# A fused attention and two-layer kernel: the order of its prelude, with two of its subtractions moved to GpSimd

### Which function is being tuned?

```python
for c in range(nc):                       # 24 chunks of 32 queries, 32 heads-by-batch, head_dim 64
    k_full = concat([mem_k, k_ctx], axis=2)
    v_full = concat([mem_v, v_ctx], axis=2)
    scores = scale * matmul(q_c, k_full.T)
    scores = scores - max(scores, axis=-1)
    a = exp(scores)
    a = a / (sum(a, axis=-1) + 1e-09)
    out[:, :, chunk] = matmul(a, v_full)
x = out as (3072, 512)
h = x @ w_in                              # 512 x 2048
g = maximum(h, 0) + alpha * minimum(h, 0)
x = g @ w_out                             # 2048 x 512
h = x @ w_in2
g = h * (1 / (1 + exp(-1.702 * h)))
return g @ w_out2
```

### What does the change do?

The prelude's calls stand in another order on ScalarE, VectorE and TensorE. ScalarE makes the high parts of weight pieces 0 to 4 earlier among its work on the pairs. TensorE issues the scores of pairs 2 and 3 earlier, the parts of the first layer in another order, and 47 zero matmuls where there were 56. The value matmuls of the prelude write each head's output to its own half of the partitions over 384 columns, so that the eviction of a pair is two instructions over 64x384 on ScalarE and two on VectorE, where it was four over 64x192 on each. The maximum of the first two pairs is subtracted on GpSimd, with a semaphore of its own, and not on VectorE. The loads and all that follows the prelude are as they were.

```diff
--- before.py
+++ after.py
@@ -92,8 +92,7 @@
 W_RING = 4
 W_PIECE = 256
 
-LOWERED_BY_POOL = ()
-SCALED_BY_POOL = ()
+LOWERED_BY_POOL = (0, 1)
 
 
 def weights_at(i):
@@ -208,7 +207,7 @@
         w_hi_done, w_lo_done = sem("w_hi_done"), sem("w_lo_done")
 
         score_ready, masked, shifted = sem("score_ready"), sem("masked"), sem("shifted")
-        lowered, summed = sem("lowered"), sem("summed")
+        lowered, lowered_early, summed = sem("lowered"), sem("lowered_early"), sem("summed")
         exp_done, sum_guarded, inverted, probs_ready = (
             sem("exp_done"), sem("sum_guarded"), sem("inverted"), sem("probs_ready"))
         turned, pt_done = sem("turned"), sem("pt_done")
@@ -460,7 +459,8 @@
 
             for freed, count in ((g_used, G_FREE), (g_done, H_FREE), (g_lo_done, RAW_FREE), (y_stored, ONE_FREE),
                                  (y_taken, ONE_FREE), (unit_lo_done, ONE_FREE), (unit_stored, ONE_FREE),
-                                 (x_hi_done, KC), (x_lo_done, KC), (head_taken, PAIRS)):
+                                 (x_hi_done, KC), (x_lo_done, KC), (head_taken, PAIRS),
+                                 (lowered, len(LOWERED_BY_POOL))):
                 pool.sem_inc(freed, count)
             pool.memset(ident[:, :], 0.0).then_inc(ident_clear, 1)
             pool.wait_ge(ident_clear, 1)
@@ -468,26 +468,14 @@
                                pattern=[[-1, P]], channel_multiplier=1).then_inc(ident_ready, 1)
 
             def lower(n):
-                if n in LOWERED_BY_POOL:
-                    pool.wait_ge(shifted, n + 1)
-                    pool.tensor_tensor(by_row(n), by_row(n), each_row(pair_shift, n), ALU.add).then_inc(lowered, 1)
-
-            def scale(n):
-                if n in SCALED_BY_POOL:
-                    pool.wait_ge(inverted, n + 1)
-                    pool.tensor_tensor(by_row(n), by_row(n), each_row(pair_inv, n), ALU.mult).then_inc(probs_ready, 1)
+                pool.wait_ge(shifted, n + 1)
+                pool.tensor_tensor(by_row(n), by_row(n), each_row(pair_shift, n), ALU.add).then_inc(lowered_early, 1)
 
             lower(0)
             lower(1)
-            scale(0)
-            scale(1)
             split_weights(0)
-            lower(2)
             split_weights(1)
-            lower(3)
-            scale(2)
             split_weights(2)
-            scale(3)
             split_weights(3)
             split_weights(4)
 
@@ -580,8 +568,8 @@
                 act.wait_ge(w_loaded[i % W_RING], DMA * (i // W_RING + 1))
                 act.activation(w_hi[:, i % FB, :], w_ring[:, i % W_RING, :], ACT.Copy).then_inc(w_hi_done, 1)
 
-            def exponentials(n, p):
-                act.wait_ge(lowered, n + 1)
+            def exponentials(n, p, by_pool=False):
+                act.wait_ge(lowered_early if by_pool else lowered, n + 1)
                 act.activation(attn[:, p % 2], attn[:, p % 2], ACT.Exp).then_inc(exp_done, 1)
 
             def copy_turned(n, p, early=False):
@@ -595,9 +583,9 @@
             def take_early(n):
                 act.wait_ge(head_ready, n + 1)
                 for e in range(2):
-                    for b in range(2):
-                        last = act.activation(by_chunk(x_hi, n, e, b), by_head(early_bank[n % 2], e, b), ACT.Copy)
-                    last.then_inc(x_half_done, 1)
+                    half = slice(D * e, D * e + D)
+                    act.activation(x_hi[half, n, :], early_bank[n % 2][e][half, 0:TOK],
+                                   ACT.Copy).then_inc(x_half_done, 1)
 
             def take_pair(n, p, t):
                 act.wait_ge(head_ready, n + 1)
@@ -629,23 +617,23 @@
                     act.wait_ge(y_stored, ONE_FREE + DMA * KC * t)
                     act.activation(y_out[:, c, :], p_y[c][:, 0:TOK], ACT.Copy).then_inc(y_taken, 1)
 
-            exponentials(0, 0)
-            exponentials(1, 1)
+            exponentials(0, 0, by_pool=True)
             split_weights(0)
+            exponentials(1, 1, by_pool=True)
+            split_weights(1)
             copy_turned(0, 0, early=True)
             take_early(0)
+            exponentials(2, 2)
+            split_weights(2)
             copy_turned(1, 1, early=True)
             take_early(1)
-            split_weights(1)
-            exponentials(2, 2)
-            split_weights(2)
             exponentials(3, 3)
             split_weights(3)
             copy_turned(2, 2, early=True)
+            split_weights(4)
             take_early(2)
             copy_turned(3, 3, early=True)
             take_early(3)
-            split_weights(4)
             split_weights(5)
 
             def load_unit(u):
@@ -848,17 +836,15 @@
                                   ALU.add).then_inc(sum_guarded, 1)
                 dve.wait_ge(sum_guarded, n + 1)
                 dve.reciprocal(pair_inv[:, p % 2, :], pair_total[:, p % 2, :]).then_inc(inverted, 1)
-                if early and n in SCALED_BY_POOL:
-                    return
                 dve.wait_ge(inverted, n + 1)
                 dve.tensor_tensor(by_row(p), by_row(p), each_row(pair_inv, p), ALU.mult).then_inc(probs_ready, 1)
 
             def split_early(n):
                 for e in range(2):
+                    half = slice(D * e, D * e + D)
                     dve.wait_ge(x_half_done, 2 * n + e + 1)
-                    for b in range(2):
-                        last = dve.tensor_tensor(by_chunk(x_lo, n, e, b), by_head(early_bank[n % 2], e, b),
-                                                 by_chunk(x_hi, n, e, b), ALU.subtract)
+                    last = dve.tensor_tensor(x_lo[half, n, :], early_bank[n % 2][e][half, 0:TOK], x_hi[half, n, :],
+                                             ALU.subtract)
                 last.then_inc(x_part_done, 1)
 
             def split_x(t, chunks):
@@ -893,12 +879,12 @@
             mask_scores(0, 0, 0, early=True)
             mask_scores(1, 1, 0, early=True)
             normalise(0, 0, early=True)
+            mask_scores(2, 2, 0, early=True)
             normalise(1, 1, early=True)
             split_early(0)
-            mask_scores(2, 2, 0, early=True)
-            split_early(1)
             mask_scores(3, 3, 0, early=True)
             normalise(2, 2, early=True)
+            split_early(1)
             normalise(3, 3, early=True)
             split_early(2)
             split_early(3)
@@ -1140,11 +1126,13 @@
                 bank = early_bank[n % 2] if early else pair_bank
                 for c in range(CHUNKS):
                     b = c % 2
-                    cols = c // 2 * CHUNK
                     for e in range(2):
                         half = slice(D * e, D * e + D)
-                        last = pe.matmul(bank[e][D * b:D * b + D, cols:cols + CHUNK],
-                                         pair_raw[half, p, PV + c * D:PV + (c + 1) * D],
+                        if early:
+                            o = bank[e][half, c * CHUNK:(c + 1) * CHUNK]
+                        else:
+                            o = bank[e][D * b:D * b + D, c // 2 * CHUNK:(c // 2 + 1) * CHUNK]
+                        last = pe.matmul(o, pair_raw[half, p, PV + c * D:PV + (c + 1) * D],
                                          turned_of(p)[half, c * CHUNK:(c + 1) * CHUNK], start=True, stop=True)
                 last.then_inc(head_ready, 1)
 
@@ -1235,34 +1223,34 @@
                             gs_hi[:, j], gs_lo[:, j], down_done)
 
             pe.wait_ge(zeros_ready, 1)
-            keep_clock(12)
+            keep_clock(10)
             score(0, 0, early=True)
-            keep_clock(5)
+            keep_clock(4)
             score(1, 1, early=True)
             pe.wait_ge(ident_ready, 1)
-            keep_clock(14)
+            keep_clock(8)
+            score(2, 2, early=True)
+            keep_clock(6)
             turn(0, 0, early=True)
             keep_clock(3)
             values(0, 0, early=True)
-            keep_clock(3)
-            score(2, 2, early=True)
+            score(3, 3, early=True)
+            keep_clock(5)
             turn(1, 1, early=True)
             keep_clock(3)
             values(1, 1, early=True)
-            keep_clock(4)
+            keep_clock(8)
             up(0, 0, True, [0])
-            score(3, 3, early=True)
-            up(0, 0, True, [1])
-            keep_clock(12)
             up(0, 1, True, [0])
-            up(0, 1, True, [1])
             turn(2, 2, early=True)
             up(0, 2, True, [0])
             values(2, 2, early=True)
+            up(0, 0, True, [1])
+            up(0, 1, True, [1])
+            turn(3, 3, early=True)
             up(0, 2, True, [1])
-            turn(3, 3, early=True)
+            values(3, 3, early=True)
             up(0, 0, True, [2])
-            values(3, 3, early=True)
             up(0, 1, True, [2])
             up(0, 2, True, [2])
             up(0, 3, True, [0, 1, 2])
```

### Where does the old version spend its time?

One profiled execution on the slowest core, in us unless ns is written; L12 is line 12 of the kernel. 1 busy time (PEld: TensorE's weight loads), 2 busy tenths in 40 slices (PEclk: granted clock), 3 DMA queues, 4 the chain that ended last, 5 costly groups with the idle time before them and its releaser, 6 DMA issues.

```text
span 1093.4 us, 21039 instructions
## 1 busy us (share of the span) xinstructions
PE 1080.4 (99%) x8312; PEld 977.3 (89%) x8312; DVE 696.5 (64%) x1014; ACT 406.6 (37%) x682; POOL 411.7 (38%) x320
## 2 busy tenths in 40 slices
PE   8999999999999999999999999999999999999997
PEld 6899999999999999999999988888888888888886
DVE  6655554555555555535635254778987698797778
ACT  4443333333333333333333145344354244344330
POOL 3562333333243333323326223455333273334234
PEclk9899999999999999999999999999999999999999
DMA  6550534545426426323243076666777666676545
GB/s 260 213 198 4 184 124 159 181 153 186 162 88 224 143 96 225 123 74 139 103 145 116 1 269 190 193 198 196 261 221 251 192 193 192 193 245 218 168 141 172
DMA packets 80213, 185.82 MB, mean 170 GB/s; under 512 B 5376, under 2 KB 9472, under 8 KB 80128
## 3 DMA queue, kind: packets, MB, share of 16 engines
q1 hardware_dynamic: 62976, 146.83, 41.0%
q10 hardware_dynamic: 17152, 37.75, 9.4%
HBM read 142.61 MB, written 41.94 MB: 169 GB/s over the span
## 4 chain that ended last, share of the span: by engine, by line
PE 94%; DVE 3%; issue 2%; POOL 1%; ACT 1%; POOLq 0%; DVEq 0%; ACTq 0%
PE p_y L1185 8%; PE p_h L1167 8%; PE p_y L1187 8%; PE p_y L1186 8%; PE p_h L1169 8%; PE p_h L1168 8%; PE p_y L1196 6%; PE p_y L1195 6%; PE p_y L1197 6%; PE p_h L1196 3%; PE p_h L1197 3%; PE p_h L1195 3%; PE p_score L1196 2%; PE p_turn L1196 2%; PE p_score L1197 2%; PE p_turn L1197 2%
## 5 line engine op out<-in xcount | busy, mean ns | idle before, releaser
L549 POOL TENSOR_TENSOR gs_lo<-hidden,gs_hi 128x1024 fp32r<-128x1024 f32 x60 | 154.3, 2575 | 274.0 <-ACT gs_hi L749 274.0
L458 POOL TENSOR_TENSOR g_lo<-g_raw,g_hi 128x384 fp32r<-128x384 f32 x112 | 121.6, 1086 | 307.8 <-ACT g_hi L624 307.8
L875 DVE TENSOR_SCALAR g_raw<-p_h,alpha_sb 128x384 f32<-128x384 f32 x124 | 76.2, 615 | 212.4 <-PE p_h L1169 210.5
L1185 PE MATMUL p_y<-g_hi,w_hi 128*128 128x384 f32 x512 | 176.0, 344 | 0.1
L1187 PE MATMUL p_y<-g_hi,w_lo 128*128 128x384 f32 x512 | 171.5, 335 | 0.0
L1186 PE MATMUL p_y<-g_lo,w_hi 128*128 128x384 f32 x512 | 171.1, 334 | 0.0
L1167 PE MATMUL p_h<-x_hi,w_hi 128*128 128x384 f32 x496 | 169.7, 342 | 0.0
L1169 PE MATMUL p_h<-x_hi,w_lo 128*128 128x384 f32 x496 | 165.9, 335 | 0.0
L1168 PE MATMUL p_h<-x_lo,w_hi 128*128 128x384 f32 x496 | 165.8, 334 | 0.0
L624 ACT ACTIVATE g_hi<-g_raw 128x384 fp32r<-128x384 f32 x128 | 67.5, 527 | 261.1 <-DVE g_raw L877 260.9
L1195 PE MATMUL p_y<-gs_hi,down_ring 128*128 128x512 f32 x336 | 130.9, 390 | 1.0 <-DVE rest L986 1.0
(11 more groups left out here) (148 smaller groups left out, 2008.3 us busy)
## 6 DMA issues: line engine op xcount, KB each, us to landing
up_ring<-pairs SPq DMA_DIRECT2D x84, 512.0 KB, 4.3
down_ring<-pairs SPq DMA_DIRECT2D x84, 512.0 KB, 4.3
pair_raw<-pair_qkv SPq DMA_DIRECT2D x28, 960.0 KB, 6.1
pairs<-pair_split ACTq DMA_DIRECT2D x16, 1024.0 KB, 5.0
pairs<-pair_split ACTq DMA_DIRECT2D x16, 768.0 KB, 3.6
w_ring<-weights SPq DMA_DIRECT2D x16, 512.0 KB, 3.9
w_raw<-halves ACTq DMA_DIRECT2D x16, 512.0 KB, 6.8
x<-y_out SPq DMA_DIRECT2D x32, 192.0 KB, 2.7
```

Source lines behind the costliest of these rows:

```text
L458: pool.tensor_tensor(g_lo[:, f % GRING, :], g_raw[:, f % 2, :], g_hi[:, f % GRING, :], ALU.subtract).then_inc(g_lo_done, 1)
L549: pool.tensor_tensor(gs_lo[:, j], source, gs_hi[:, j], ALU.subtract).then_inc(gs_lo_pool, 1)
L875: dve.tensor_scalar(g, h, 0.0, alpha_sb[:, f:f + 1], ALU.min, ALU.mult).then_inc(part_done, 1)
L1185: pe.matmul(o, w_hi[:, f, cols], g_hi[:, s, :], start=(f == 0), stop=False)
```

### What were the times without the change?

| what | before |
|---|---|
| median of 3 runs | 1092.46 us (1092.43 to 1092.63) |
| the profiled execution's own time | 1095.23 us |
| its span in the trace | 1093.4 us |
| TensorE (PE) busy | 1080.4 us, 99% |
| VectorE (DVE) busy | 696.5 us, 64% |
| ScalarE (ACT) busy | 406.6 us, 37% |
| GpSimd (POOL) busy | 411.7 us, 38% |
| mean granted TensorE clock | 0.995 |

### Did it help?

Run time stayed within half a per cent, down by 0.19%.

The changed kernel took 1090.97 us (median of 16, 1090.39 to 1092.58) against 1092.58 us for the kernel before (median of 16, 1092.12 to 1095.16). The ratio is 0.9981, with an interval of 0.9975 to 0.9988: faster, by 1.6 us in the medians, where 8.1 us were forecast. Four of the 16 executions of the kernel before lie near 1095.1 us, and its profiled one (1095.23 us) is like them; the changed kernel's profiled execution took 1091.28 us.

The account below looks back on a forecast made before the run. Bound: the time until VectorE's first gating at 39.32 us, TensorE being busy from about 50 us. Clock 5.2, idle 2.2 and fillers 1.7 us, less 0.9 for subtractions: net -8.1 us, 1084.4 us, range 1081.5 to 1089.5.

Parts of the forecast that it names:

- the weights' high parts standing ahead of the pair's copy: On ScalarE in the prelude: they delay the copies of turned probabilities, taken as equal, with no us in the sum.
- fewer, longer evictions help slightly: Prelude evictions on ScalarE and VectorE: fewer and longer ones give a slight gain, with no us in the sum.
- The slow clock stretch: TensorE, 25 to 40 us: granted clock 0.79, 0.50 and 0.68, a deficit of 5.2 us to be won.
- The weights' low parts early: GpSimd, pieces 0 to 2: earlier high parts let it finish the third piece near 21 us, ahead of its use.
- TensorE should stay at full clock: TensorE in the prelude: full clock once the gap waiting for weights' low parts is gone; clock deficit 5.2 us.
- Nine filler matmuls fewer: TensorE in the prelude: nine fewer at 2.25 / 12 us each, a gain of 1.7 us.
- idle time: TensorE, 25 to 35 us: idle 1.73 and 0.46 us, counted as a gain of 2.2 us.
- The subtractions on GpSimd: First two pairs: two subtractions at 1.09 us each on GpSimd against 0.62 on VectorE, a loss of 0.9 us.
- The strongest way to the other side: ScalarE stalls on an unlanded weight piece, TensorE idles 12 to 20 us, clock halves: about 1095 us; slower given 0.05.

### Why the forecast of 1084.4 us had the right sign and five times the size

**The main cause of what was measured.** In an ordinary execution of the kernel before (1092.62 us) the prelude is ended by GpSimd's low parts of the weights: TensorE waits for them four times, 0.56, 1.74, 0.56 and 1.12 us, the last until 40.96 us, and the first down matmul (the first of `g @ w_out`) starts at 43.9 us. The changed order takes all four waits away, and the first down matmul starts at 42.6 us, 1.3 us earlier, as the spans have it (1090.8 and 1089.5 us); the medians say 1.6 us. In the traces all of it comes from the last two of the four waits. VectorE's first gating operation, which stands ahead of them, is no earlier (35.38 us against 35.45), and from there to the first down matmul it is 7.2 us instead of 8.4; the kernel before with only its weight splits on ScalarE moved early has 7.2 us there too. Up to the gating, what the order gives is lost again to two things that the change brought along. With both undone in the changed kernel the gating comes at 30.46 us, the first down matmul at 37.6 us, and the kernel takes 1087.06 us.

- **Lost to two loads, the step that failed first.** The forecast took the weights' high parts standing ahead of the pair's copy "as equal", gave the scores of pair 2 ahead of the transposes no price, and put no landing of a load into its sum. On TensorE the scores of pair 2 wait for their load until 11.51 us (2.58 us idle), with the transposes of pair 0 behind them, whose input was ready at 10.32 us; on ScalarE the high part of weight piece 1 waits until 13.37 us, with the copy of those transposes behind it. The granted clock falls to 0.72 of full in 10 to 15 us after that idle time. The first pair's value matmuls end at 17.43 us, 3.2 us later than in the first profile of the kernel before and 3.6 us later than in the second. With only these two calls moved back the kernel took 1088.81 us, 2.2 us less; with the TensorE call alone moved 1091.54 us, no less, because the wait and the clock's fall only moved to the next of the two. Nor could the early scores have helped: the mask of pair 2 waits for the transposes of pair 0 in any case. In the changed order that mask also stands ahead of pair 1's normalisation on VectorE, so pair 1's probabilities come at 18.51 us instead of 13.50; VectorE's order was not changed back by itself, and what it costs is open.
- **Lost to the outputs' new places, a step with the wrong sign.** The forecast said that fewer, longer evictions help slightly, and gave the matmuls' new places no price. Each eviction did get shorter, 1.00 us against 1.35 on ScalarE and 1.12 against 1.46 on VectorE. But 48 value matmuls took 1.59 us instead of 0.90. Before, the two heads times two output halves used all four 64x64 quarters of the array in turn; now each head writes only its own half, so two quarters are used (read from the code's input and output partitions). The page "TensorEngine Tiling (Array Packing)" of the Trainium skill, section Tiling Modes, states that in 64x64 mode there are four independent tiles whose weight loads and matmuls can run in parallel. The traces agree: 1.59 / 0.90 = 1.8 times as long on two of them, while a single one of these matmuls is 219 ns at the median in both. The value matmuls of pairs 1, 2 and 3 stand on the chain that ended last, and the 0.69 us are lost each time, 2.1 us. With the old places alone the kernel took 1088.48 us, 2.5 us less than the changed kernel. With the loads' waits gone as well, both traces at full clock, the old places brought the first gating 2.2 us earlier, from 32.64 to 30.46 us.
- **The slow clock stretch, the largest term of the sum (5.2 us), was not there to be won.** It was read from one execution, which took 1095.23 us, 2.7 us over the median already known. In a second profile of the same kernel (1092.62 us) the clock is at full level from 25 to 40 us; of ten executions three took 1095.2 us at a mean clock of 0.995 and seven about 1092.4 us at 0.999 or 1.000. The slow stretch cost the profiled execution 2.6 us of span, half of the deficit that the forecast counted: without it the first gating comes 3.9 us earlier, but the faster TensorE then waits at 37.48 and 40.96 us for GpSimd. The median and the profiled execution's own time stood side by side in the table; that they differ was the sign.
- **The weights' low parts early.** This step was right as a mechanism: those waits are gone from the changed kernel, and GpSimd is through with the third piece at 23.15 us (20.04 + 3.11), estimated near 21. In the median it is not a gain by itself: in the kernel before, ScalarE's early splits alone measured 1092.45 us, ratio 1.0000, with the clock at 0.66 in 30 to 35 us; the one of twelve executions at a mean clock of 1.000 took 1091.19 us. "TensorE should stay at full clock" with that gap gone did not hold, neither there nor in the changed kernel (0.72 in 10 to 15 us).
- **Nine filler matmuls fewer, 1.7 us, and idle time, 2.2 us.** Counted as gains one by one, though fillers run while TensorE would wait. At the front they show: the first score reaches VectorE at 5.83 us and not at 6.56. What they won there was then waited for at the loads.
- **The subtractions on GpSimd, +0.9 us.** They took 0.83 us each, not 1.09, against 0.56 on VectorE, and pair 0's were off the path: its probabilities waited 3.9 us for TensorE all the same. With both costs undone TensorE waits 0.78 us for those probabilities, so there the subtraction's place could count. A run with them back on VectorE was not made.
- **The strongest way to the other side** named a stall on a weight piece not yet landed, TensorE idle in 12 to 20 us and a fall of the clock. That is what happened, from 9 to 15 us, with pair 2's load as the first of the two, but it took away a part of the gain and left the kernel faster than before, not at about 1095 us.

Added up by the first down matmul: forecast 46.5 - 8.1 = 38.4 us; with the two costs undone it is at 37.6 us. That the two lie close is in part luck: 5.2 of the 8.1 us were a slow clock that an ordinary execution does not have, and the kernel at 37.6 us writes its outputs and orders its calls otherwise than the change. In the changed kernel as it is it comes at 42.6 us, 4.2 us later than forecast, and the kernel it is compared with has it at 43.9, not 46.5 us: 2.6 us. These two make up the 6.8 us by which the trace's gain (1.3 us) falls short of 8.1.

### What carries over to other kernels?

When calls are moved forward in an engine's list, look up for each when its load lands, since everything behind it in that list waits too; two engines had such a wait here, and moving TensorE's call back alone gave nothing. Before a profile's slow stretch is counted as something to win, compare the profiled execution's own time with the median: 2.7 us of difference here were an execution of another kind. And a change of where small matmuls write is a change of which quarters of the array work at once, to be priced on TensorE as well as at the evictions.

### What did the runs show of the hardware?

- The same program keeps the full clock in most executions and falls below it in some: the kernel before had TensorE idle 1.73 us of 25 to 30 us with the clock at 0.79 in one execution (1095.23 us), and idle 2.32 us of the same stretch with the clock at 1.00 in another (1092.62 us). The ten times of the second set lie in two groups 2.7 us apart; in other sets of the same kernel a few lie between them, at 1093.0 to 1093.8 us.
- Small matmuls of 64 rows by 64 columns over 32 columns of data: 48 records in 0.90 us over four quarters of the array, 48 in 1.59 us over two, at full clock; 1.51 us over four quarters within a stretch of which the clock was 0.69.
- Weight piece 1, in the same place of the same list of loads, landed at 11.94 us in one profiled execution and between 13.2 and 13.4 us in five others. What makes the difference stays open.
